# Turning prob and xn in attention by column-tiled fp32 products with the identity

### What is the reference?

```python
# q, k, v: 4 x 8 x 768 x 64, mem_k, mem_v: 4 x 8 x 8 x 64, all fp32
for c in range(nc):                                  # 24 chunks of 32 queries
    c_start = c * chunk
    c_end = c_start + chunk
    l_start = max(0, c_start - left_ctx)             # 16 to the left
    r_end = min(S, c_end + right_ctx)                # 8 to the right
    q_c = q[:, :, c_start:c_end]
    k_full = np.concatenate([mem_k, k[:, :, l_start:r_end]], axis=2)
    v_full = np.concatenate([mem_v, v[:, :, l_start:r_end]], axis=2)
    scores = scale * np.matmul(q_c, k_full.transpose(0, 1, 3, 2))
    scores = scores - np.max(scores, axis=-1, keepdims=True)
    a = np.exp(scores)
    a = a / (np.sum(a, axis=-1, keepdims=True) + 1e-09)
    out[:, :, c_start:c_end] = np.matmul(a, v_full)
...
x = attn_out.transpose(0, 2, 1, 3).reshape(B * S, H * D)
# then: gate and skip scores x @ w_gate, x @ w_skip; experts; the dense layer
```

### What was edited?

`turn_tiled` makes a 128x128 turned tile by four fp32 products. Each has 32 columns of the tile as its stationary operand, the identity of 128 columns as its moving operand, and writes 32 rows of the PSUM bank. It replaces `pe.transpose` in the turns of xn and of prob. The turns of the logits and those of the later stages stay as they were.

```diff
+            def turn_tiled(bank, t, x):
+
+                for r in range(QT):
+                    last = pe.matmul(bank[CHUNK * r:CHUNK * (r + 1), t * P:(t + 1) * P],
+                                     x[:, CHUNK * r:CHUNK * (r + 1)], ident[:, :], start=True, stop=True)
+                return last
+
...
                     for t in range(TPG):
-                        last = pe.transpose(ps_xT[:, t * P:(t + 1) * P], xn[g % 2][:, t, :], ident[:, :])
+                        last = turn_tiled(ps_xT, t, xn[g % 2][:, t, :])
                     last.then_inc(s_xT, 1)
...
                     for t in range(TPG):
-                        last = pe.transpose(ps_pT[:, t * P:(t + 1) * P], prob[g % 2][:, t, :, :].rearrange("p w h -> p (w h)"),
-                                            ident[:, :])
+                        last = turn_tiled(ps_pT, t, prob[g % 2][:, t, :, :].rearrange("p w h -> p (w h)"))
                     last.then_inc(s_pT, 1)
```

### Where does the old version spend its time?

How to read it: one execution, slowest core, us unless ns; L and a number is a source line. 1 busy time by engine, 2 the same in 40 slices (tenths; PEclk the granted TensorE clock), 3 DMA queues, 4 the chain that set the end, 5 groups by cost and what they waited for, 6 DMA issues and landing times.

```text
span 669.7 us, 13066 instructions
## 1 busy us (share of the span) xinstructions
PE 649.0 (97%) x4861; PEld 543.0 (81%) x4864; DVE 459.6 (69%) x820; ACT 319.5 (48%) x504; POOL 172.1 (26%) x210
## 2 busy tenths in 40 slices
PE   4999989999999999999999999999999999999998
PEld 3888855788999999988788888888888888888886
DVE  4788866876667666797899883378889516888500
ACT  3454531557555555564455554345455424445311
POOL 6512122476677366404200012100000220000000
PEclk9999999999999999999999999999999999999999
DMA  8999994878676497703511115111111111110011
GB/s 306 334 320 353 322 356 150 245 226 290 208 242 211 163 309 223 253 21 117 215 34 64 63 48 189 47 64 63 61 35 63 55 72 49 46 63 32 0 64 63
DMA packets 32505, 101.07 MB, mean 151 GB/s; under 512 B 6012, under 2 KB 6156, under 8 KB 32336
## 3 DMA queue, kind: packets, MB, share of 16 engines
q1 hardware_dynamic: 26288, 87.12, 37.7%
q0 software_dynamic: 6176, 13.41, 5.7%
HBM read 87.11 MB, written 16.80 MB: 155 GB/s over the span
## 4 chain that ended last, share of the span: by engine, by line
PE 90%; DVE 4%; DMA 2%; issue 1%; ACT 1%; SPq 1%; DVEq 0%; ACTq 0%
PE ps_c L1621 8%; PE ps_c L1622 8%; PE ps_c L1623 8%; PE ps_b L1623 5%; PE ps_b L1622 5%; PE ps_b L1621 5%; PE ps_h L1621 4%; PE ps_h L1623 4%; PE ps_h L1622 4%; PE ps_y L1621 4%; PE ps_s L1491 4%; PE ps_o L1506 4%; PE ps_y L1622 3%; PE ps_y L1623 3%; PE ps_f L1623 2%; PE ps_f L1621 2%
## 5 line engine op out<-in xcount | busy, mean ns | idle before, releaser
L1216 DVE TENSOR_TENSOR w_lo<-raw,w_hi 128x1024 fp32r<-128x1024 f32 x64 | 79.1, 1247 | 42.5 <-ACT w_hi L838 41.1
L838 ACT ACTIVATE w_hi<-raw 128x1024 fp32r<-128x1024 f32 x64 | 67.8, 1060 | 47.3 <-PE ps_y L1623 39.4
L1239 DVE TENSOR_TENSOR u_lo<-u_f,u_hi 128x1792 fp32r<-128x1792 f32 x27 | 54.7, 2024 | 45.8 <-ACT u_hi L827 45.8
L1621 PE MATMUL ps_c<-c_hi,u_lo 128*128 128x512 f32 x216 | 84.3, 390 | 1.5 <-ACT f_p L793 1.2
L1623 PE MATMUL ps_c<-c_hi,u_hi 128*128 128x512 f32 x216 | 84.1, 389 | 0.0
L1622 PE MATMUL ps_c<-c_lo,u_hi 128*128 128x512 f32 x216 | 84.0, 389 | 0.0
L1621 PE MATMUL ps_h<-x_hi,w_lo 128*128 128x256 f32 (+1 forms) x256 | 71.4, 279 | 2.0 <-DVE w_lo L1216 1.1
L1622 PE MATMUL ps_h<-x_lo,w_hi 128*128 128x256 f32 (+1 forms) x256 | 71.9, 281 | 0.0
L1623 PE MATMUL ps_h<-x_hi,w_hi 128*128 128x256 f32 (+1 forms) x256 | 71.9, 281 | 0.0
L778 POOL DMA_INDIRECT out<-f_out,order x16 | 17.6, 1100 | 207.9 <-ACT f_out L793 207.3
L793 ACT ACTIVATE f_u<-ps_c 128x512 f32<-128x512 f32 x58 | 34.7, 598 | 66.7 <-PE ps_c L1623 64.4
(11 more groups left out here) (240 smaller groups left out, 1500.8 us busy)
## 6 DMA issues: line engine op xcount, KB each, us to landing
raw<-wpack SPq DMA_DIRECT2D x64, 512.0 KB, 4.7
u_f<-wunit SPq DMA_DIRECT2D x27, 512.0 KB, 3.2
v_sb<-vW SPq DMA_DIRECT2D x32, 390.0 KB, 4.8
k_sb<-kT SPq DMA_DIRECT2D x32, 250.0 KB, 4.7
q_sb<-qT SPq DMA_DIRECT2D x16, 384.0 KB, 6.1
x_dram<-x_buf SPq DMA_DIRECT2D x4, 1536.0 KB, 10.8
f_in<-x_dram SPq DMA_DIRECT2D x1, 2048.0 KB, 9.0
out<-f_out SPq DMA_DIRECT2D x8, 256.0 KB, 2.0
```

What stands on the lines that cost most here:

```text
L838: act.activation(w_hi[c % RING][:, :], raw[:, c % RAW, :], ACT.Copy).then_inc(s_whi, 1)
L1216: dve.tensor_tensor(w_lo[c % RING][:, :], raw[:, c % RAW, :], w_hi[c % RING][:, :].bitcast(F32), ALU.subtract).then_inc(s_wlo, 1)
L1239: dve.tensor_tensor(u_lo[n % UBUF][:, 1:8, :], u_f[n % UBUF][:, 1:8, :], u_hi[n % 2][:, :, :].bitcast(F32), ALU.subtract).then_inc(s_ulo, 1)
L1621: pe.matmul(out_, a_lo, b_hi, start=first, stop=False, skip_group_check=goes_on)
```

### How fast was the old version?

| | |
|---|---|
| median of 3 runs | 670.09 us (670.0 to 670.23) |
| profiled execution | 671.51 us, its span 669.7 us |
| TensorE busy in the span | 649.0 us (97%) |
| VectorE busy in the span | 459.6 us (69%) |
| ScalarE busy in the span | 319.5 us (48%) |
| mean granted TensorE clock | 0.997 |
| turn of xn, one matrix instruction | 291 ns, 96 of them |
| turn of prob, one matrix instruction | 283 ns, 96 of them |
| scores, one matrix record | 292 ns, 768 records for 384 products |

### What happened to the run time?

The kernel now needs 4.1% more time.

The kernel with the change takes 697.47 us, the kernel before 670.23 us beside it: a ratio of 1.041 with a 95% interval of 1.0391 to 1.0429. The forecast was 690.3 us with 693.5 us as its upper bound, so the direction was right and the size was not. The profiled execution took 701.39 us, about 4 us more than the median, with a span of 699.6 us. Some executions of most kernels here had a lower mean granted clock (0.963 to 0.982) and took some 10 to 18 us longer; the ratios and the differences between kernels do without them.

A forecast was written before the change was run, and what follows sets the result against it. TensorE was taken to bound attention. The turn of xn (0.27 us) and the way from prob's turn (0.37 us) add 0.64 us a step, 20.5 us over 32 groups, on 670.1 us; forecast 690.3 us, between 686 and 693.5 us.

The forecast's parts named there:

- TensorE sets the pace of attention, and the turns lie on the path: Attention stage: TensorE busy throughout, a step takes 2.57 us, and all 20.5 us added lie on the path.
- given back later: End of attention: a slower step could clear the backlog of transfers and give back 1 to 3 us.
- The transfers could set the step and absorb the turns: Attention: transfers, busy 0.95, set the step, TensorE fills time; total stays near 670.1 us; within 0.2% given 0.02.
- A step grows by 0.64 us, 20.5 us in all: Attention pipeline: a step grows by 0.64 us to 3.2 us, over 32 groups of three tiles 20.5 us.
- The turn of xn: Attention step: three tiles of xn turned by twelve products occupy TensorE 0.66 us instead of 0.39, 0.27 us more.
- The way from the turn of prob to the values product: Attention step, start to start: 1.17 us becomes 1.54 us with the copy by ScalarE, 0.37 us more.
- Nothing else moves: Attention step: 24 small products replace six full-array transposes, and nothing else in the kernel changes.
- The price of the new products: Attention turns: twelve products shaped like the score products occupy TensorE about 0.66 us, against 0.39 us for three transposes.

### Why the prediction had the side right and the size wrong

**What the change cost, and from what.** The kernel went from 670.23 to 697.47 us, 27.2 us more, all of it in attention. Two causes add up. First and larger, the turns take more TensorE time: a step of the attention pipeline went from 2.56 to 3.08 us, which is 16 us over the stage. Second, and the cause of the miss: the two turns of a step went from 6 matrix records to 48, TensorE runs out of instructions in its first pass over the code, and stands still. In the profiled execution these holes, in the middle of a group of products and with no semaphore to wait for, were 10.3 us between 20 and 72 us, up to 2.3 us each. Turning each tile by one full-array product, the same arithmetic with 12 records in the turns of a step, left no hole, and took 692.69 us against 669.63 us. Writing out TensorE's loop over the later batches, which changes no product, brought 10.3 us of holes into them too and took 714.79 us. The same edit on the kernel before, with few instructions in a step, brought holes of 0.2 and 0.6 us, and a ratio of 1.0016 (0.998 to 1.0052).

**TensorE sets the pace of attention, and the turns lie on the path: right.** The start of the routing moved by 30.4 us in the profiles and the span by 29.9 us; nothing was absorbed or given back later.

**The transfers could set the step and absorb the turns: rightly held unlikely.** From 72 to 120 us TensorE was busy for 47.8 of 48 us at a higher step time, with the transfers down to 0.83 of the time. And with the loads of q, k and v in the kernel before cut to a few columns, the transfers fell from 331 to 25 GB/s between 20 and 72 us, and its attention stage ended only 0.7 us earlier.

**A step grows by 0.64 us, 20.5 us in all: 0.12 us a step too much.** It grows by 0.52 us. (670.1 and 20.5 make 690.6 us, where the forecast says 690.3.) The turn of xn was put at 0.27 us and measured 0.29 us. The way from the turn of prob to the values product was put at 0.37 us and measured 0.44 to 0.50 us. The term that was missing has the other sign: the gate product used to take up 0.35 us before the full-array turn began, and takes up 0.05 us ahead of a column-tiled turn, which starts beside it. The run with full-array products shows it from the other side, with 0.33 us for the gate product and 3.21 us for a step. By itself this error would have put the forecast 4 us too high.

**"Nothing else moves": this is the step that failed.** The price of the new products, taken from the shape of the score products, was right: twelve of them take up 0.65 to 0.68 us, as read. But the forecast counted only the time of the products and put the supply of instructions at nothing, without a reason. It cost about 11 us in the profiled execution: 10.3 us of holes between 20 and 72 us, and 0.5 us before. From the records of both TensorE rows, a step had (1229 + 1218) / 52 x 2.56 = 120 instructions and now has (1605 + 1597) / 48 x 3.08 = 205.

The Trainium skill, "Runtime: NRT & Kernel Launch", section "Instruction fetch mechanics", gives 256 instructions to a block; an estimate by it is that a block now lasts 256 / 205 x 3.08 = 3.8 us where it lasted 5.5 us.

The trace had 10 blocks in 52 us, one in 5.2 us. This mean is what TensorE used up with its holes, and no measured upper bound. But the kernel before with its loop written out took 10 blocks in the same 52 us as well, and stood still for 0.2 us: what came in time for 120 instructions a step came too late for 205.

**Why the blocks come late.** With q, k and v transfers cut to a few columns, the same code waited 1.7 us instead of 10.3 us between 20 and 72 us, with three of its four holes at instructions where the change had one too. So the fetch is delayed by the data transfers that run beside it. The view of transfers in slices of 0.1 us shows which part is delayed. With full transfers the blocks that TensorE lacked started 0.1 to 1.7 us before it ran dry, with small ones 1.9 to 2.6 us before. From the start of such a block to TensorE's next instruction it was 2.2 to 2.5 us with full and 2.5 to 3.0 us with small transfers. So the start of the block comes late, and the way behind it gets no longer. What holds the start back was not measured.

**What follows a hole.** In the profiled execution the granted clock fell to half, 1.2 GHz, behind the hole of 2.0 us that ended at 25.07 us: it was 0.50 from 26 to 29 us, the mean of the stretch from 24 to 32 us was 0.79, and the 20 records of one turn took 1.42 us instead of 0.79 us. The step of 4.73 us from 25.66 to 30.39 lost 1.6 us in this way without a hole in it. Behind the five later holes, three of them about as long, the clock stayed at 1.00. Steps, holes and this clock make 16 + 10.8 + 1.6 of the 30.4 us in the profiled execution (10.8 with a hole of 0.5 us before 20 us); about 2 us stay unassigned. They need not come from the holes: the form with full-array products has none, and its stage ended 23.0 us later than before, 1.6 us more than 31 steps of 3.25 us in place of 2.56 us. How the other executions, shorter by 4 us in the median, share out the 11 us was not measured either; most had a mean clock of 0.998 against 0.995 in the profiled one, so a part of the 4 us may be this fall of the clock.

### What carries over to other kernels?

When a change replaces few instructions of an engine by many small ones, count the instructions per microsecond beside the time of the work itself, and compare with a kernel whose instruction blocks came in time, above all in straight code that runs once beside heavy data transfers. Here a hole in the middle of a group, put down to "issue", there in the first pass over a loop and gone in the next, was a wait for instructions; one test is to write the loop out and see whether the hole comes back. The border between column-tiled and full-array work costs time as well (0.30 us here): price both neighbours of what is changed.

### What did the runs show of the hardware?

With 205 instructions in a step, instruction blocks came every 5.2 us beside transfers at 204 GB/s, with holes, and ten of them within 40 us beside small transfers. With 120 instructions in a step they came every 5.2 us beside 336 GB/s, with a hole of 0.2 us. TensorE went on 2.2 to 2.5 us after the start of a block that it lacked; one such block took 1.06 us of that. Three transposes of fp32 tiles took up 0.39 us, the same three tiles as full-array fp32 products 0.77 us, as four-part tiled products 0.68 us. The Trainium skill, "TensorEngine Tiling (Array Packing)", section "Gotcha 2: Feature Incompatibilities", says that column tiling excludes the transpose mode for fp32; no run here tried the two together. A tiled group could begin 0.05 us after another tiled group with three 32-column products, where a full-array one began 0.33 to 0.35 us after it.
